# GpSimd begins the split of a token pair's x when the local heads are out, and splits all operands of the second pair

## What was changed

For pairs 0 and 1 GpSimd's order becomes: first sum (T1, needs B11 and B12 alone), copy and low part of B11, then the three other sums, six copies and six low parts. The first sum waits only for the local jobs of the pair's last batch, the second for the strided ones; for pair 2 too. All seven operands of pair 1 are split by GpSimd; ScalarE's three copies and VectorE's three low parts of step 0 are gone.

```diff
-X1_POOL = 4
@@ GpSimd
         def x_sums(n, k):
-            if k == 0 and n < TP:
-                m = min(B, (2 * T * (n + 1) - 1) // S + 1) * PAIRS
-                pool.wait_ge(turned_out, x_job(m - 1, 1) + 1)
+            if k < 2 and n < TP:
+
+                m = min(B - 1, (2 * T * (n + 1) - 1) // S) * PAIRS + (PAIRS // 2, PAIRS)[k] - 1
+                pool.wait_ge(turned_out, x_job(m, 1) + 1)
             elif k == 0:
                 pool.wait_ge(xt_out, 2 * DC * (n - TP + 1))
             x_sum(n, k)
         def x_high(n, o):
-            if o == O_B11:
-                pool.wait_ge(x_summed, 4 * n + 4)
+            pool.wait_ge(x_summed, 4 * n + (1 if o == O_B11 else 4))
-        for n, end in ((0, NPROD), (1, X1_POOL)):
-            for k in range(4):
+        for n in range(2):
+
+            x_sums(n, 0)
+            x_high(n, O_B11)
+            x_low(n, O_B11)
+            for k in range(1, 4):
                 x_sums(n, k)
-            for o in range(end):
+            for o in range(1, NPROD):
                 x_high(n, o)
-            for o in range(end):
+            for o in range(1, NPROD):
                 x_low(n, o)
@@ ScalarE
-            if n == 1 and o == X1_POOL:
-                act.wait_ge(x_hi_done, NPROD + X1_POOL)
-            if s == 0:
-                for o in range(X1_POOL, NPROD):
-                    x_high(1, o)
@@ VectorE
-            if n == 1 and o == X1_POOL:
-                dve.wait_ge(x_ready, NPROD + X1_POOL)
-            if s == 0:
-                for o in range(X1_POOL, NPROD):
-                    x_low(1, o)
```

## What the kernel has to compute

```
attn = softmax(where(mask, q k^T / 8, -1e9));  x = attn v
P = exp(x w_gate - max), normalised over rows and columns 8 times
x = sum over e of P[:, e] * (relu(x w1[e]) w2[e])        # 512 -> 1024 -> 512
xn = x / rms(x) * rms_g
out = (silu(xn w_gate2) * (xn w_val)) w_out              # 512 -> 1536 -> 512
```

## Where the time went without the edit

| what | value |
|---|---|
| median of 3 runs | 2140.06 us |
| the profiled execution | 2140.75 us |
| its span, first to last instruction | 2138.9 us |
| TensorE busy | 2070.7 us, 97% |
| VectorE busy | 1339.3 us, 63% |
| ScalarE busy | 726.1 us, 34% |
| GpSimd busy | 329.3 us, 15% |
| mean granted TensorE clock | 0.99 of full |

### Profiler output for the unedited kernel

The page is one execution under the profiler, slowest core; times in us unless marked ns, Lnnn a source line. Parts: engine busy times, 40 slices in busy tenths (PEclk is TensorE's granted clock), DMA queues, the critical chain, the costliest instruction groups (busy, mean ns, idle before and its releaser), DMA issues.

```text
span 2138.9 us, 28004 instructions
## 1 busy us (share of the span) xinstructions
PE 2070.7 (97%) x10852; PEld 1858.5 (87%) x10852; DVE 1339.3 (63%) x2330; ACT 726.1 (34%) x1573; POOL 329.3 (15%) x357
## 2 busy tenths in 40 slices
PE   8999999999999999999999999999997699999998
PEld 7889898889899898989989899898987588888887
DVE  6765775566555665656556565655656676676666
ACT  5642234223223332332233233233225533333332
POOL 2730100000000000000010000001002433333332
PEclk9999999999999999999999999999999899999999
DMA  6300000000000000000000000000010000000002
GB/s 209 129 1 20 21 21 25 30 21 25 20 20 20 21 34 21 25 21 20 20 20 27 28 21 24 20 21 20 21 34 15 1 16 30 15 30 16 30 16 89
DMA packets 34515, 65.36 MB, mean 31 GB/s; under 512 B 3952, under 2 KB 5968, under 8 KB 34384
## 3 DMA queue, kind: packets, MB, share of 16 engines
q1 hardware_dynamic: 34384, 63.57, 9.3%
HBM read 58.84 MB, written 4.72 MB: 30 GB/s over the span
## 4 chain that ended last, share of the span: by engine, by line
PE 89%; DVE 5%; POOL 3%; ACT 2%; issue 1%; DMA 0%; DVEq 0%; POOLq 0%; SPq 0%; ACTq 0%
PE ps L1090 28%; PE ps L1091 28%; PE ps L1089 28%; PE ps L1054 2%; POOL wa_raw L444 2%; PE ps L1025 1%; POOL x_raw L422 1%; PE ps L1041 1%; DVE x_lo L764 1%; DVE wa_lo L775 1%; DVE acc L834 1%; ACT acc L603 1%; PE ps L1016 1%; DVE h_sum L842 0%; PE ps L1064 0%
## 5 line engine op out<-in xcount | busy, mean ns | idle before, releaser
L1089 PE MATMUL ps<-x_hi,wa_hi 128*128 128x384 f32 x1848 | 628.1, 340 | 51.2 <-DVE x_lo L764 27.9
L1090 PE MATMUL ps<-x_lo,wa_hi 128*128 128x384 f32 x1848 | 626.6, 339 | 0.0
L1091 PE MATMUL ps<-x_hi,wa_lo 128*128 128x384 f32 x1848 | 624.4, 338 | 0.0
L1091 PE MATMUL ps<-w_hi,h_lo 128*128 128x512 f32 x1368 | 542.5, 397 | 0.0
L1090 PE MATMUL ps<-w_lo,h_hi 128*128 128x512 f32 x1368 | 540.5, 395 | 0.0
L1089 PE MATMUL ps<-w_hi,h_hi 128*128 128x512 f32 x1368 | 534.1, 390 | 3.7 <-DVE w_lo L780 2.7
L827 DVE SCALAR_TENSOR_TENSOR acc<-ps,plan,acc 128x512 f32<-128x512 f32 x504 | 377.0, 748 | 139.5 <-PE ps L1091 139.4
L1089 PEld LDWEIGHTS ps<-x_hi,wa_hi 128*128 128x128 f32 x1848 | 350.4, 190 | 90.6 <-issue 29.1
L1090 PEld LDWEIGHTS ps<-x_lo,wa_hi 128*128 128x128 f32 x1848 | 350.3, 190 | 28.0
L570 ACT ACTIVATE h_sum<-ps 128x384 f32<-128x384 f32 x396 | 193.3, 488 | 484.0 <-PE ps L1091 483.9
L1091 PEld LDWEIGHTS ps<-x_hi,wa_lo 128*128 128x128 f32 x1848 | 350.3, 190 | 0.0
(11 more groups left out here) (111 smaller groups left out, 1285.6 us busy)
## 6 DMA issues: line engine op xcount, KB each, us to landing
raw<-stream SPq DMA_DIRECT2D x164, 256.0 KB, 3.0
out<-acc SPq DMA_DIRECT2D x18, 256.0 KB, 2.0
v_sb<-v_loc SPq DMA_DIRECT2D x8, 390.0 KB, 3.1
v_sb<-v_str SPq DMA_DIRECT2D x8, 319.9 KB
q_sb<-q_str SPq DMA_DIRECT2D x8, 315.0 KB, 3.7
k_sb<-k_str SPq DMA_DIRECT2D x8, 315.0 KB, 3.9
k_sb<-k_loc SPq DMA_DIRECT2D x8, 304.0 KB, 4.1
q_sb<-q_loc SPq DMA_DIRECT2D x8, 288.0 KB, 3.6
```

What stands on the lines that cost most here:

```text
L1089: nc.tensor.matmul(out_ap, a_hi, b_hi, start=first, stop=False, **free)
L1090: nc.tensor.matmul(out_ap, a_hi, b_lo, start=False, stop=False, **free)
L1091: return nc.tensor.matmul(out_ap, a_lo, b_hi, start=False, stop=last, **free)
```

## Expected

The prediction took VectorE's three splits in step 0 to hold up TensorE. It summed 3.0 us (step 0) and 0.9 (clock), GpSimd's added work costing nothing, to 3.9 off: 2136.4 us, range 2133.0 to 2139.6.

## Timing with the edit

Change in run time: -0.25%.

| | before | changed |
|---|---|---|
| median, us (8 runs each) | 2140.3 | 2135.19 |
| lowest to highest | 2139.71 to 2144.61 | 2134.73 to 2136.11 |
| ratio, 95% interval | | 0.9975 [0.9966, 0.9984] |
| profiled execution; its span | 2140.75; 2138.9 | 2134.93; 2133.1 |
| first matmul of step 0 to first matmul of step 2 (TensorE's timeline) | 37.25 | 33.36 |

The changed kernel is faster by 5.1 us, 0.25%, in the median. The two profiled executions are 5.8 us apart. Of these 3.89 us lie between the first matmul of step 0 (111.07 before, 111.22 now) and the first of step 2 (148.32 before, 144.58 now). The other 1.9 us lie behind step 2, where the two kernels are the same.

What follows compares the result with a forecast made beforehand.

Steps and rivals of the forecast that it cites:

- What bounds the kernel: Step 0, 111 to 128 us: VectorE's three splits, 7.50 us, set TensorE's time; A22 waits 1.78 us; GpSimd's chain does not.
- the prediction's own paragraph on the lock: VectorE and GpSimd operations with both inputs in SBUF run one after the other; a blocked h_lo could cost 0 to 1.0 us.
- Part 1, 3.0 us: Step 0: without ScalarE's three copies and VectorE's three splits, step 1 starts at about 124.36 instead of 127.38, 3.0 us earlier.
- the 1 us that I had named as a sign of being wrong: Step 0: an h_lo of VectorE taking over 1 us would show the prediction wrong.
- the 0.85 that VectorE had to spare: Step 0: VectorE's work ahead of the last h_lo ends near 122.9, with 0.85 us to spare.
- The price of 0: Step 0: VectorE's h_lo at about 121.9 standing behind a GpSimd sum of pair 2 was taken to cost 0.
- Part 2, 0.9 us of clock: Start of step 1: the half clock from 126 to 129 us goes with the long hole, gaining 0.9 us.
- Part 3, GpSimd: GpSimd's three added copies and low halves cost nothing: pair 1 done at 116.7, pair 2's sums at 124.1.
- The cover: Step 1: pair 2's sums end at 124.1, ScalarE wants them at 127.8, leaving GpSimd 3.7 us of cover.
- The cover of step 1: GpSimd's splits of pair 1 end at 116.7 and step 1 reads them from 124.4: 7.6 us of cover.
- The sum: Whole kernel: 3.0 + 0.9 = 3.9 us off, median forecast 2136.4 us, with everything behind step 2 merely shifting.
- a rival, with chance 0.2 and a price of 1.5 us: Elsewhere, for one 170 to 174 us: a half-clock stretch goes with the shift, gaining another 1.5 us, 5.4 in all; chance 0.2.

Runs made afterwards that it cites:

- the collision alone: Kernel before with one added wait: GpSimd begins pair 2's sums only after VectorE's three low parts of step 0; median 2137.32 us, steps 0 and 1 34.19.
- all_late: Changed kernel with GpSimd's old order and waits for pairs 0 and 1, still splitting all seven operands; median 2135.51 us, steps 0 and 1 33.58.
- before_pe15: Kernel before with fifteen extra matmuls into an unused bank in step 20; median 2143.07 us, steps 0 and 1 38.94.
- pool_plus4: Changed kernel with GpSimd held up by four repeated copies of pair 1; median 2135.58 us, steps 0 and 1 33.36.
- copies_moved: Kernel before with GpSimd making ScalarE's three copies of pair 1, VectorE keeping its three low parts; median 2140.66 us, steps 0 and 1 38.81.
- pool_plus10: Changed kernel with GpSimd held up by ten repeated copies of pair 1; median 2140.53 us, steps 0 and 1 39.42.
- early_only: Kernel before with GpSimd's first sum and split of B11 early for pairs 0 and 1, ScalarE and VectorE keeping their operands; median 2136.37 us.

## Afterwards

### Why the prediction was right, and where it was not

**What bounds the kernel.** Right in place, and half right in cause. The holes before S1 and A22 went as read, and that before step 1 shrank. But I called VectorE's three splits the cause, and they alone, without the sums of GpSimd, would have been done before the snapshot (the collision alone). The change works because it takes away one of the two sides of the collision. The rows for this were in the prediction's own paragraph on the lock: 2.69 against 7.50 us. I used them for a risk of the change and not for the question what else would remove the hole. The page's row was no support either. The 27.9 us that TensorE waits for L764 are three waits near 1654, 1684 and 1711 us, at the switch to the gated block, and none of them lies in step 0. After the change they are 27.8:

```profile
L1081 PE MATMUL ps<-x_hi,wa_hi 128*128 128x384 f32 x1848 | 626.9, 339 | 48.4 <-DVE x_lo L759 27.8
```

Only the rows of step 0 itself carried the reading.

**Part 1, 3.0 us.** S1 right behind logits(0), A22 without a wait, step 1 at 124.54 where 124.36 was forecast and the whole profile lies 0.15 later: right to 0.1 us. VectorE's h_lo took 1.12 us. That is over the 1 us that I had named as a sign of being wrong, and yet it cost nothing, as the 0.56 us lay within the 0.85 that VectorE had to spare. The price of 0 was partly luck: in all_late, where GpSimd's operations lie a little otherwise, the same h_lo took 1.74 us and cost 0.22.

**Part 2, 0.9 us of clock.** Right in the profile: 1.00 from 111 to 150 us. Two profiles of the code of before paid this 0.9, and the third (before_pe15) 1.7 more. Three profiles don't tell what it pays on average.

**Part 3, GpSimd.** Last low part of pair 1 at 106.11 + 10.73 = 116.84 for 116.7, last sum at 124.85 for 124.1; the sums took 8.04 instead of 7.4, where VectorE's h_lo ran beside them. The cover was real: 3.8 us of delay cost nothing (pool_plus4). It ends at 4.7 us and not at 3.7: ScalarE's part of it was 3.1, as the sums took longer, and the slack of the snapshot, 1.6, was left out. The cover of step 1 against the last low part, 124.4 - 116.7, is 7.7 us and not 7.6.

**The sum.** Steps 0 and 1 gave 3.89 us for 3.9. The total gave 5.1 in the median and 5.8 in the profiles. The step that was off is the one in which everything behind step 2 was taken to shift as a whole, with nothing for the clock; I had this only as a rival, with chance 0.2 and a price of 1.5 us. Its number came (over 4.3 us), but its mechanism is not shown. At the place that it named nothing was gained: from 164 to 176 us the clock stood at 0.72 in the changed profile and at 0.76 before. In the profiles 1.56 of the missing 1.9 us lie between steps 95 and 103, where the changed kernel's own code differs from itself by 1.2. That the profiles gave 5.8 is then in part luck. So the forecast that the change would most likely stay within 0.2% was off by a little: 0.25%.

**Open.** How the 1.2 us of the medians divide is not settled. They can come from steps 0 and 1 of the kernel before, when its clock stays at half for longer, and from where the clock falls later on. Runs without a profile show only the mean clock of the whole execution, and one profile of each kernel doesn't give the mean of a stretch. One hint points at the kernel before. In all eleven measurements of kernels that differ from it up to step 2, with the known cost of extra matmuls taken off, the median came out 0.2 to 2.5 us better against it (1.3 on average) than steps 0 and 1 of the profiles give, and this holds for the two that were no better in steps 0 and 1 too (copies_moved and pool_plus10). What the eleven share is the kernel that they are compared with: it may usually pay more in steps 0 and 1 than the 37.25 us of its one profile, or more behind them. In all three profiles of its code step 122 takes 14.20 us where it takes 13.9 in all others, at full clock; why isn't known.

### What to carry to other kernels

When an operation takes two to three times its usual time in one place, look at what the neighbouring engine does there before moving the work: here one added wait on the other engine gave 3.06 of 3.89 us with no work moved. An engine's idle time ahead of a collision has a worth, as what runs earlier there no longer stands in the way later (2.52 us in early_only). And a gain of a few us in a kernel of 2 ms comes with 1 to 2 us from the clock of either sign, which one profile of each can't tell from the edit. Compare the edited stretch and the median apart, profile the kernel before more than once, and look in the trace whether a wait that the page sums up lies in the stretch that you change.

### What the hardware showed

Operations of VectorE and GpSimd with two inputs in SBUF slowed each other in both directions: three low parts of VectorE took 2.69 us alone and 5.88 and 7.50 beside GpSimd's sums, an h_lo of 0.56 us up to 2.06, and GpSimd's four sums 7.4 alone and 7.8 to 9.0 beside VectorE. VectorE's operations with one input in PSUM (`h_sum<-ps,h_sum`, `h_lo<-ps,h_hi`) kept their 0.53 to 0.56 us in steps 0 and 1 of all 14 profiles, beside GpSimd's chain too.

The clock after a hole in TensorE's work: in steps 0 and 1 it stayed full behind holes of up to 1.36 us (1.33 at 115.28), and was at half some time behind those of 1.77, 1.78, 1.82, 2.73 and 4.82 us, for different lengths in before and before_pe15. The length of the hole alone doesn't settle it: behind the hole of 2.70 us near 335 us the same code met full clock in one profile and half clock in the other.
